# Softmax reciprocals of two heads: from an on-chip spread of 768 columns to a 12-column transpose, a DRAM buffer and a broadcast read

## What was changed

Once both heads of a pair have their reciprocals, TensorE turns the 128 x 12 tile in one transpose into unused columns of the bank of the assignment products, VectorE copies the 12 x 128 result to SBUF, SyncE writes it to a DRAM buffer of 2 x 768 and, when that has landed, reads each head's row back onto 64 partitions of `rsb`. The widening, the six transposes and ScalarE's copy are gone, and the first scores of a block wait for nothing of it. In the last head the reciprocals are computed earlier. The diff, without the renamed fields of the helper tuples:

```diff
@@ -134,7 +134,7 @@
         minn = place("minn", [P, 2, 8], F32, C0, 1216)
         den = place("den", [P, 2, 8], F32, C0, 1280)
-        rec = place("rec", [P, 2, 8], F32, C0, 1344)
+        rec = place("rec", [P, 2, NT], F32, C0, 1344)
         cst = place("cst", [P, 8], F32, C0, 1408)
@@ -173,7 +173,10 @@
         cnat = place("cnat", [P, D], F32, O10, 2 * HB + 768)
         ccat = place("ccat", [P, 2 * D], F32, O10, 2 * HB + 1024)
+        recrow = place("recrow", [2 * NT, P], F32, O10, 2 * HB + 1536)
+        recpark = nc.dram_tensor("recpark", (2, S), F32, kind="Internal").ap()
         mskin = place("mskin", [P, NT, 2 * NC], F32R, C0, 1664)
+        recrow_last = place("recrow_last", [2 * NT, P], F32, C0, 1664)
         masks0 = place("masks0", [P, 2, NT, D + NC], F32R, PB0, NT * HB)
...
@@ -337,9 +341,12 @@
             return fixed is None or present(fixed, kind)
 
-        def spread_slot(fixed):
-
-            return ps_w[1] if fixed == NH else ps_s
+        def rec_slot(fixed):
+            return ps_s[0:2 * NT, 1, HALF:HALF + P] if fixed == NH - 1 else assign_bank(fixed)[0:2 * NT, HALF:HALF + P]
+
+        def row_of(fixed):
+            return (recrow_last if fixed == NH - 1 else recrow)[:, :]
+
 
@@ -349,6 +356,10 @@
 
             eng.wait_ge(constants_made, 1)
+
+        def pairs_up(u, fixed):
+
+            return u == 1 and (fixed is None or 1 <= fixed < NH)
 
...
@@ -574,11 +585,30 @@
                         load_out1(0)
 
-                return SyncWork(weights_ahead, assemble, next_qk, next_v, move_half, send_masks, behind)
+                def park():
+                    if not pairs_up(u, fixed):
+                        return
+                    apart(sp)
+                    sp.wait_ge(reciprocals_copied, pair + 1)
+                    sp.dma_start(recpark.rearrange("s (t p) -> (s t) p", p=P), row_of(fixed)).then_inc(reciprocals_parked, 16)
+
+                def land():
+                    if not spreads(u, fixed):
+                        return
+                    apart(sp)
+                    sp.wait_ge(reciprocals_parked, 16 * pair)
+                    if fixed != 2:
+                        sp.wait_ge(attention_written, 2 * (pair - 1))
+                    for s in range(2):
+                        sp.dma_start(rsb[s * D:(s + 1) * D, :], recpark[s:s + 1, :].to_broadcast([D, S]))\
+                          .then_inc(reciprocals_spread, 16)
+
+                return SyncWork(weights_ahead, assemble, next_qk, next_v, move_half, send_masks, behind, park, land)
 
             def blk(n, u, fixed, pair):
                 own = work(n, u, fixed, pair)
                 if u == 0:
+                    own.land()
                     own.assemble(True)
@@ -593,6 +623,7 @@
                     own.move_half()
                     own.send_masks()
+                    own.park()
 
@@ -616,12 +647,16 @@
             head1.next_qk()
             head1.send_masks()
+            head1.park()
             blocks(sp, blk)
             head14, head15, head16 = (work(*at(n)) for n in range(NH - 2, NH + 1))
+            head14.land()
             head14.weights_ahead()
             head15.weights_ahead()
             head14.move_half()
             head15.move_half()
+            head15.park()
+            head16.land()
             head16.move_half()
@@ -687,8 +722,6 @@
                     return
                 h, s, number, ts = scored(n, u, fixed, t)
-                if t == 0 and spreads(u, fixed):
-                    pe.wait_ge(reciprocals_copied, pair)
                 if ts == 0:
@@ -712,19 +745,14 @@
                 last.then_inc(scores_done, 1)
 
-            def spread(at):
+            def turn(at):
                 n, u, fixed, pair = at
-                if not spreads(u, fixed):
+                if not pairs_up(u, fixed):
                     return
-                pe.wait_ge(reciprocals_widened, pair)
-                if scored(n, 0, fixed, 0):
-                    pe.wait_ge(scores_cut, NT * (n + 1) + 1)
-                if fixed == NH:
-                    pe.wait_ge(probs_low, UNITS * NH)
-                for t in range(NT):
-                    last = pe.transpose(spread_slot(fixed)[:, t // 3, (t % 3) * P:(t % 3 + 1) * P],
-                                        rsb[:, t * P:(t + 1) * P], ident[:, :])
-                last.then_inc(reciprocals_spread, 1)
+                if fixed == NH - 3:
+                    slot_free(pe, n, fixed, ASG_AT)
+                pe.wait_ge(reciprocals_done, n + 1)
+                pe.transpose(rec_slot(fixed), rec[:, :, :].rearrange("p s t -> p (s t)"), ident[:, :]).then_inc(reciprocals_turned, 1)
 
@@ -733,6 +761,8 @@
                 if fixed == 0 and j == 0:
                     pe.wait_ge(scores_cut, 4)
+                if fixed == NH - 3 and j == 8:
+                    pe.wait_ge(reciprocals_copied, pair + 1)
                 if j in (0, 2):
@@ -834,7 +864,6 @@
                 before, after = (Place(n + i, 1 - u, None if fixed is None else fixed + i, None) for i in (-1, 1))
                 if u == 0:
-                    spread(here)
                     probs_t(here, 1)
@@ -882,6 +911,7 @@
                     pv(here, 2)
                     probs_t(here, 6)
+                    turn(here)
                     assign(here, SECOND)
@@ -906,7 +936,8 @@
                 if s == 0 and j in (0, 3):
                     pe.wait_ge(scores_cut, NT * NH)
-                    pe.wait_ge(reciprocals_copied, ATT - 1)
+                    if j:
+                        pe.wait_ge(reciprocals_copied, ATT)
                 elif s == 0 and j in (1, 2):
@@ -954,7 +985,7 @@
                                     pe.wait_ge(output_copied, NH)
                                 elif m == 2:
-                                    pe.wait_ge(reciprocals_copied, ATT)
+                                    pe.wait_ge(probs_low, UNITS * NH)
                             o = m * P
@@ -1056,6 +1087,7 @@
             pv(at(1), 0)
             assign(at(1), FIRST)
+            turn(at(1))
             assign(at(1), SECOND)
@@ -1074,7 +1106,6 @@
             pv(at(1), 6)
             blocks(pe, blk)
-            spread(at(14))
             probs_t(at(14), 1)
@@ -1102,6 +1133,7 @@
             pv(at(14), 8)
             up_part(0, 0)
+            turn(at(15))
             probs_t(at(15), 2)
@@ -1125,7 +1157,6 @@
             up_part(0, 4)
             up_part(0, 5)
-            spread(at(16))
             up_part(0, 6)
...
@@ -1190,11 +1221,6 @@
                     act.activation(pbuf[:, s, ts, :], sf[:, ts % 2, :], ACT.Exp, bias=minn[:, s, ts:ts + 1],
                                    scale=-1.0, accum_out=den[:, s, ts:ts + 1]).then_inc(probs_done, 1)
-
-                def spread_out():
-                    if spreads(u, fixed):
-                        act.wait_ge(reciprocals_spread, pair)
-                        act.activation(two(rsb[:, :]), spread_slot(fixed)[:, :, 0:HALF], ACT.Copy).then_inc(reciprocals_copied, 1)
 
...
@@ -1528,7 +1552,6 @@
             hidden_hi(0, 0)
             bend(0, 1)
-            head16.spread_out()
             hidden_hi(0, 1)
...
@@ -1795,11 +1818,21 @@
                         return
                     if fixed is None or fixed >= 2:
-                        dve.wait_ge(reciprocals_widened, pair)
+                        dve.wait_ge(reciprocals_turned, pair)
                     dve.wait_ge(probs_done, NT * n + NT)
                     dve.tensor_scalar(dsum[:, 0:NT], den[:, u, 0:NT], 1e-9, None, ALU.add).then_inc(denominators_done, 1)
                     dve.wait_ge(denominators_done, n + 1)
                     dve.reciprocal(rec[:, u, 0:NT], dsum[:, 0:NT]).then_inc(reciprocals_done, 1)
+
+                def row():
+                    if not pairs_up(u, fixed):
+                        return
+                    dve.wait_ge(reciprocals_turned, pair + 1)
+                    if on(fixed, "asg"):
+                        dve.wait_ge(assignment_products, n + 4)
+                    if fixed != 1:
+                        dve.wait_ge(reciprocals_spread, 2 * 16 * pair)
+                    dve.tensor_copy(row_of(fixed), rec_slot(fixed)).then_inc(reciprocals_copied, 1)
 
...
@@ -1906,6 +1939,7 @@
                     own.low(5)
                     own.cut(4)
+                    own.row()
                     own.assigned()
...
@@ -2140,7 +2175,9 @@
             head15.low(0)
             head15.low(1)
+            head15.reciprocals()
             head15.low(2)
+            head15.row()
             head15.low(3)
@@ -2148,7 +2185,6 @@
             head15.low(7)
             first_sum(0)
-            head15.reciprocals()
             head15.low(8)
@@ -2619,23 +2655,13 @@
                     if u == 0 and on(fixed, "o"):
                         pool.wait_ge(outputs_added, n)
-                        pool.wait_ge(reciprocals_copied, pair)
+                        pool.wait_ge(reciprocals_spread, 2 * 16 * pair)
```

(28 more changed lines are left out.)

## The program it belongs to

```python
# q, k, v: batch 2, 8 heads, 768 rows, 64 columns (16 batch-heads, "heads" below); 16 clusters
q_assign = np.argmax(q_n @ c_n, axis=-1); k_assign = np.argmax(k_n @ c_n, axis=-1)
mask = q_assign[:, :, :, None] == k_assign[:, :, None, :]
scores = np.where(mask, scale * q @ k.T, -1e9)
attn = np.exp(scores - scores.max(-1, keepdims=True))
attn = attn / (attn.sum(-1, keepdims=True) + 1e-9)      # the division of this case
x = (attn @ v), heads side by side: 1536 x 512
x = piecewise(x @ w_in) @ w_out                         # 512 -> 2048 -> 512
x = rmsnorm(x) * rms_g
out = (silu(x @ w_gate) * (x @ w_val)) @ w_out2         # 512 -> 1536 -> 512
```

## Where the time went without the edit

| | us |
|---|---|
| median of 3 runs | 808.62 |
| profiled execution | 809.41 |
| its span | 807.6 |
| PE, DVE, ACT, POOL busy | 796.6, 644.8, 489.3, 405.7 |
| granted TensorE clock | 1.00 of full speed |
| attention, from the span's start to about | 275 |
| PE busy in 275 to 808 | 525.41 of 533 |
| q and k transfers between tiles, 192 KB, from issue to landing | 3.3 and 3.2 |

### Profiler output for the unedited kernel

One profiled execution on the slowest core, in us unless ns is written; L12 is line 12 of the kernel. 1 busy time (PEld: TensorE's weight loads), 2 busy tenths in 40 slices (PEclk: granted clock), 3 DMA queues, 4 the chain that ended last, 5 costly groups with the idle time before them and its releaser, 6 DMA issues.

```text
span 807.6 us, 15425 instructions
## 1 busy us (share of the span) xinstructions
PE 796.6 (99%) x5378; PEld 732.1 (91%) x5378; DVE 644.8 (80%) x1224; ACT 489.3 (61%) x897; POOL 405.7 (50%) x362
## 2 busy tenths in 40 slices
PE   8999999999999999999999999999999999999998
PEld 7999999999988988998998999888999999999997
DVE  7999999999988886666666679997777887878666
ACT  4888888889987876655655678777432222222221
POOL 3143443165578855635444356954394763919000
PEclk9999999999999999999999999999999999999999
DMA  6774484474441102100200200110210202101102
GB/s 159 171 176 112 105 192 110 107 175 116 102 110 46 37 2 59 47 1 27 79 1 27 79 1 28 57 49 2 58 35 1 79 1 57 36 27 27 41 34 84
DMA packets 64995, 53.65 MB, mean 66 GB/s; under 512 B 30016, under 2 KB 52544, under 8 KB 64928
## 3 DMA queue, kind: packets, MB, share of 16 engines
q1 hardware_dynamic: 63824, 52.15, 24.8%
q10 hardware_dynamic: 1104, 0.62, 0.3%
HBM read 27.30 MB, written 3.15 MB: 38 GB/s over the span
## 4 chain that ended last, share of the span: by engine, by line
PE 89%; DVE 6%; ACT 2%; issue 2%; DVEq 0%; ACTq 0%
PE ps L932 33%; PE ps L960 14%; PE ps L974 12%; PE ps L758 8%; PE ps L741 8%; PE ps L708 5%; PE ps L711 4%; PE ps L804 1%; PE ps L805 1%; DVE gl L1988 1%; PE ps L781 1%; PE ps L675 1%; PE ps L827 1%; PE ps L725 1%; DVE xr L2007 0%
## 5 line engine op out<-in xcount | busy, mean ns | idle before, releaser
L932 PE MATMUL ps<-th,wh 128*128 128x256 f32 x840 | 238.9, 284 | 2.3 <-DVE pair L1919 1.7
L932 PE MATMUL ps<-tl,wh 128*128 128x256 f32 x840 | 237.7, 283 | 0.0
L932 PE MATMUL ps<-th,wl 128*128 128x256 f32 x840 | 237.7, 283 | 0.0
L932 PEld LDWEIGHTS ps<-th,wh 128*128 128x128 f32 x840 | 161.0, 192 | 5.8 <-DVE pair L1919 2.3
L932 PEld LDWEIGHTS ps<-tl,wh 128*128 128x128 f32 x840 | 161.0, 192 | 2.0
L932 PEld LDWEIGHTS ps<-th,wl 128*128 128x128 f32 x840 | 161.0, 192 | 0.0
L2489 POOL TENSOR_TENSOR wl<-wraw,wh 128x448 fp32r<-128x448 f32 x80 | 102.6, 1307 | 1.3
L1782 DVE TENSOR_SCALAR_CACHE_REDUCE sf<-ps 128x768 f32<-128x768 f32 x96 | 91.4, 954 | 12.8 <-PE ps L711 10.3
L1791 DVE TENSOR_TENSOR ptl<-ps,pth 128x512 fp32r<-128x512 f32 x144 | 94.9, 683 | 5.1 <-ACT pth L1181 4.8
L1181 ACT ACTIVATE pth<-ps 128x512 fp32r<-128x512 f32 x144 | 82.6, 588 | 23.3 <-PE ps L758 17.2
L1191 ACT ACTIVATE pbuf<-sf,minn 128x768 f32<-128x768 f32 x96 | 89.0, 928 | 2.9 <-DVE sf L1782 1.4
(11 more groups left out here) (157 smaller groups left out, 1788.2 us busy)
## 6 DMA issues: line engine op xcount, KB each, us to landing
k<-atile SPq DMA_DIRECT2D x30, 192.0 KB, 3.2
q<-atile SPq DMA_DIRECT2D x28, 192.0 KB, 3.3
o1raw<-in_moe_w_out SPq DMA_DIRECT2D x8, 512.0 KB, 3.8
vnat<-in_v SPq DMA_DIRECT2D x16, 192.0 KB, 3.2
wraw<-in_moe_w_in SPq DMA_DIRECT2D x24, 128.0 KB, 2.4
moved<-osb SPq DMA_DIRECT2D x16, 192.0 KB, 4.2
wraw<-in_moe_w_val SPq DMA_DIRECT2D x24, 128.0 KB, 2.5
o2raw<-in_moe_w_out SPq DMA_DIRECT2D x12, 256.0 KB, 2.9
```

The lines of the kernel that those rows point to most:

```text
L932: last = pe.matmul(dst[:, 0:HC], a[w][:, j, kt, :], b[c][:, j, kt, :], start=(opened and kt == 0 and i == 0), stop=(kt == KH - 1 and i == ...
```

## Expected

TensorE, busy 29.96 of 30 us in the attention and coupled to VectorE by the single score slot, was taken as the bound. Terms: 4.3 - 0.8 = 3.5 us saved, giving 805.1 us, range 802.3 to 809.0.

## Timing with the edit

Slower: a run takes 0.95% more time than it did.

The changed kernel is slower. It took 816.04 us, the median of 8 runs (813.54 to 820.36), against 808.20 us for the kernel before in 8 runs beside it (807.35 to 811.01). The ratio is 1.0095, with a 95% interval from 1.0077 to 1.0112: about 7.8 us more. The profiled execution is one of the faster ones, 814.27 us with a span of 812.5 us, so the traces show 4.9 us of the difference. TensorE's busy time fell a little, from 796.6 to 794.9 us.

A forecast was written before the change was run, and what follows sets the result against it.

The forecast's parts named there:

- Last pair's latency hidden: End of the attention: the last pair's latency was to lie behind dense products, adding nothing to the sum.
- PE saves 0.54 us per pair, 4.3 us over eight: Attention, TensorE: six transposes per pair add 0.65 us and one remains, so 4.3 us should go.
- The 0.1 us per pair that I gave the copy: Attention, VectorE: the added copy, estimated at 0.2 us, shows by about half, 0.8 us in all.
- The rival that I named: SyncE queue: late q and k moves stall scores 1.5 us in seven pairs, 815 us; slower by over 0.5%: 0.15.
- is off the path: Attention, GpSimd: removing its widening of the reciprocals was given no term in the sum.

## Review

### Why the prediction was wrong

I forecast 805.1 us and it came out at 816.04. The prediction said that the removed transposes would shorten the kernel by 4.3 us, less 0.8 us for a VectorE copy, and that the last pair's latency would be hidden behind dense products. Neither the gain nor the hiding came, and a loss that no term of the sum had came on top.

**The main cause.** GpSimd lost its wait of 1.44 us for the last reciprocals and its widening of 0.83 us, so its whole stream ran 2 to 4 us earlier through the hand-over from attention to the dense stages. There its instructions lay over VectorE's instructions with two inputs in SBUF and stretched them: two subtractions took 1.76 and 2.02 us instead of 0.68 and 0.97. From 257 to 300 us TensorE waited for VectorE 5.2 us instead of 1.2 us, and its granted clock averaged 0.66 over 5 us, at a cost of 1.7 us: 4.0 + 1.7 = 5.7 us. By the same matmuls of both traces the changed kernel was 0.7 us ahead at 267 us and 5.0 us behind some 20 us later, the same 5.7 us; the spans differ by 4.9 us. The fall of the clock is not needed for the loss: with only the read-back issued later, the kernel took 815.81 us, and its trace has a clock of 1.00 from 250 to 300 us and 6.0 us of such waits. One wait that puts GpSimd back to its old phase, and nothing else, brought the ratio to the kernel before from 1.0095 to 1.0032, about 5 us; in its trace the same stretch costs 0.7 us instead of 5.7. Started early in the kernel before, with no part of the new path, GpSimd's sums made it slower by 1.4 us (ratio 1.0017). Moving away only the GpSimd instructions that lay over those two subtractions took both to under 0.7 us and left the ratio at 1.0086, with overlaps again from 272 to 290 us: the phase of the stream is the cause, not one collision.

**The second cost, about 1.1 us.** "Last pair's latency hidden" was wrong on TensorE's own queue: the transpose of the last pair stood ahead of the transposes that the last head waited for, and TensorE idled 1.5 us for the reciprocals. At the same matmuls the changed kernel was 1.1 us ahead of the kernel before at 249 us and level with it at 254 us. With the transpose two units later and nothing else, its trace keeps 1.1 us at 254 us and 0.8 at 262 us. What this is worth in the end is not shown: on top of holding GpSimd the ratio went from 1.0032 to 1.0017 with overlapping intervals, and while the wait for the reciprocals went from 0.9 to 0.2 us, all of TensorE's waits there only went from 1.3 to 1.2 us.

**The step that failed in the sum** is "PE saves 0.54 us per pair, 4.3 us over eight". TensorE did lose that work, but over eleven blocks with six of those pairs, where the prediction has 3.2 us less 0.6 for the copies, the loop got 0.33 us shorter, all of it at the first pair; by 249 us, with a seventh start of a pair behind it, the changed kernel was 1.1 us ahead. A busy share of 29.96 us in 30 was read as TensorE setting the pace. Six idle transposes per pair, put back into the version with GpSimd held and the last transpose later, cost 0.16 us per pair of their 0.66; doubling VectorE's copy of 0.27 us cost 0.14 us per pair. The two nearly cancel. At three starts of a pair the changed kernel's TensorE waits up to 0.2 us for VectorE's low halves, a wait that the kernel before does not have: the old transposes filled part of it. The 0.1 us per pair that I gave the copy was nearly right.

**The rival that I named** had its time right and its cause wrong. It ended at 815 us through q and k transfers delayed behind the landing. With the read-back moved behind them the ratio was 1.0084, the same, and TensorE's waits in the changed kernel's loop show no such transfer. That 815 us came close to 816 was luck.

**GpSimd's widening "is off the path"** was the step that put the main cause at nothing: what the instruction fed was not late, but the instruction and the wait ahead of it held GpSimd back, and without them the kernel lost 5.7 us in the hand-over.

The Trainium skill's page "SBUF — State Buffer", section "Who interferes with whom", says that a VectorE instruction with two SBUF inputs contends with a GpSimd instruction that reads SBUF, and that the ports they share are an exclusive lock. The traces agree: subtractions with both inputs in SBUF went from 0.68 to 1.76 us and from 0.97 to 2.02 us and ended 0.56 and 0.28 us after the GpSimd instructions that they lay under, while those with one input in PSUM kept 0.42 us (of 256 columns) under the same GpSimd work. By that rule the prediction should have asked over which VectorE instructions GpSimd's work would lie once it started earlier.

**What stays open.** With GpSimd held and the last transpose later the kernel still stands at 1.0017 (1.0001 to 1.0033), and with the old path for the last pair at 1.0024; that rest of 1 to 2 us was not taken apart. The single runs of the changed kernel spread over 6.8 us, those of the kernel before over 3.7 us; I suppose that small shifts at the start change the overlaps, but this was not tested. One source of spread does show: the profiled execution with GpSimd held and the last transpose later, 815.18 us against a median of 810.05, lost 3.5 us before 52 us, with a granted clock of 0.57 from 20 to 28 us where the kernel before has 1.00. Why taking the copy from VectorE and giving it to ScalarE gained nothing in the loop, while a second copy on VectorE cost 0.14 us per pair, was not settled either.

### What to carry to other kernels

Work taken off GpSimd or VectorE shifts the phase of everything behind it on that engine; before removing an "idle" wait or copy, look at what its successors will lie over, and if the old phase was good, hold it with a wait. A nearly full busy row does not say that an engine sets the pace: add idle work to it, and the price per microsecond (here 0.16 us for 0.66) is a first estimate of what removing work there can give. Place a small extra instruction on an in-order queue only where its input is already there.

### What the hardware showed that I had not expected

- VectorE's 0.42 us subtraction of 256 columns took up to 2.02 us beside GpSimd, and a 512-column product with both inputs in SBUF (0.69 us alone) 1.99 us; nothing was slowed when an input lay in PSUM: in the changed kernel's trace the 144 subtractions of 512 columns that make the probabilities' low halves took 0.66 to 0.69 us each, and the dense stage's 360 instructions of 256 columns 0.41 to 0.43 us.
- An added wait on an engine that is not the bottleneck made the changed kernel about 5 us faster.
- TensorE's clock fell after one idle stretch (0.50 us busy in 2 us), and did not in the version with GpSimd's output-weight work moved behind the last head's output, whose 5.5 us of waits were split into six pieces of at most 1.7 us.
